# Sums of weights in DRAM: six accumulating transfers where there were sixteen, issued elsewhere

**Profile.** The page is one execution under the profiler, slowest core; times in us unless marked ns, Lnnn a source line. Parts: engine busy times, 40 slices in busy tenths (PEclk is TensorE's granted clock), DMA queues, the critical chain, the costliest instruction groups (busy, mean ns, idle before and its releaser), DMA issues.

```text
span 734.3 us, 12636 instructions
## 1 busy us (share of the span) xinstructions
PE 705.7 (96%) x4451; PEld 625.0 (85%) x4451; DVE 543.8 (74%) x774; ACT 405.6 (55%) x786; POOL 395.0 (54%) x411
## 2 busy tenths in 40 slices
PE   8999999999999999999898999599999999999998
PEld 6787667767767768999897989599999999999998
DVE  6238878878778885778875995957899478876684
ACT  6226656556566674454353443356676488775541
POOL 5953634534443657997858984826674246542000
PEclk9999999999999999999899999999999999999999
DMA  8637747746655304443666544616643569999413
GB/s 294 182 105 210 174 105 172 165 117 157 157 142 123 91 17 140 158 144 116 187 161 141 119 85 117 148 44 171 165 116 92 175 179 223 184 244 229 141 29 129
DMA packets 68813, 107.37 MB, mean 146 GB/s; under 512 B 15360, under 2 KB 47616, under 8 KB 67328
## 3 DMA queue, kind: packets, MB, share of 16 engines
q1 hardware_dynamic: 51072, 80.80, 38.5%
q0 software_dynamic: 9472, 21.00, 15.6%
q10 hardware_dynamic: 8208, 4.77, 2.3%
HBM read 68.71 MB, written 22.59 MB: 124 GB/s over the span
## 4 chain that ended last, share of the span: by engine, by line
PE 58%; POOL 11%; DVE 10%; issue 8%; DMA 8%; ACT 3%; SPq 1%; ACTq 0%; POOLq 0%; DVEq 0%
PE ps L1663 10%; PE ps L1665 10%; PE ps L1664 10%; PE ps L1789 8%; PE ps L1775 8%; PE ps L1763 5%; PE ps L1765 4%; DMA w_sum<-in_wq 3%; DMA sum_in<-w_sum 3%; POOL b_lo L731 2%; DVE pair L1521 2%; POOL mix L778 2%; DVE g_lo L1527 2%; DVE part L1502 2%; POOL f_lo L809 1%
## 5 line engine op out<-in xcount | busy, mean ns | idle before, releaser
L731 POOL TENSOR_TENSOR b_lo<-stage,b_hi 128x512 fp32r<-128x512 f32 x66 | 88.3, 1338 | 81.3 <-ACT b_hi L1053 81.3
L1381 DVE TENSOR_REDUCE neg_max<-ps 128x1 f32<-128x768 f32 x96 | 91.2, 951 | 23.2 <-PE ps L1765 23.0
L958 ACT ACTIVATE probs<-ps,neg_max 128x768 f32<-128x768 f32 x96 | 86.7, 903 | 31.8 <-DVE neg_max L1381 31.1
L1663 PE MATMUL ps<-b_hi,o_hi 128*128 128x256 f32 x336 | 95.3, 284 | 0.9 <-DVE o_lo L1539 0.9
L1665 PE MATMUL ps<-b_hi,o_lo 128*128 128x256 f32 x336 | 95.0, 283 | 0.0
L1664 PE MATMUL ps<-b_lo,o_hi 128*128 128x256 f32 x336 | 95.0, 283 | 0.0
L1775 PEld LDWEIGHTS ps<-ident,probs 128*128 128x128 f32 x576 | 65.2, 140 | 17.7 <-issue 8.3
L1775 PE MATMUL ps<-ident,probs 128*128 128x128 f32 x576 | 78.1, 276 | 0.0
L1452 DVE COPY probs_t<-ps 128x512 f32<-128x512 f32 x96 | 64.0, 682 | 16.7 <-PE ps L1775 16.3
L1502 DVE TENSOR_TENSOR part<-part,ps 128x384 f32<-128x384 f32 x96 | 52.3, 547 | 27.5 <-PE ps L1665 18.7
L1539 DVE TENSOR_TENSOR o_lo<-pair,o_hi 128x768 fp32r<-128x768 f32 x56 | 55.2, 996 | 21.8 <-ACT o_hi L1177 21.7
(11 more groups left out here) (142 smaller groups left out, 1968.4 us busy)
## 6 DMA issues: line engine op xcount, KB each, us to landing
qk_ops<-qk_split SPq DMA_DIRECT2D x32, 384.0 KB, 5.7
pair<-pair POOLq DMA_DIRECT2D x32, 384.0 KB, 6.4
stage<-in_w SPq DMA_DIRECT2D x46, 256.0 KB, 3.8
stage<-w_sum SPq DMA_DIRECT2D x32, 256.0 KB, 2.8
stage<-in_wq SPq DMA_DIRECT2D x28, 256.0 KB, 3.3
qk_raw<-in_qk SPq DMA_DIRECT2D x16, 384.0 KB, 4.8
qk_ops<-qk_split SPq DMA_DIRECT2D x32, 192.0 KB, 5.1
sum_in<-w_sum SPq DMA_DIRECT2D x16, 384.0 KB, 3.7
```

Of the source, the lines that this page charges most:

```text
L731: nc.gpsimd.tensor_tensor(b_lo[n % 2][:, cols], stage[n % 2][:, cols], b_hi[n % 2][:, cols].bitcast(F32), ALU.subtract).then_inc(s_lo[half ...
L958: nc.scalar.activation(probs[g % PROBS][:].rearrange("p (a b) -> p a b", a=2), scores[g % 2], ACT.Exp, bias=neg_max[:, g:g + 1], scale=1.0 ...
L1381: nc.vector.tensor_reduce(neg_max[:, g:g + 1], scores[g % 2], AX.XY, ALU.max, negate=True).then_inc(s_max, 1)
L1663: nc.tensor.matmul(psum, w_hi, m_hi, start=start, stop=False, skip_group_check=read_between)
```

**Old kernel.**

| | before |
|---|---|
| time, median of three | 737.1 us |
| time of the profiled execution | 736.22 us |
| its span in the trace | 734.3 us |
| TensorE busy | 705.7 us (96%) |
| VectorE busy | 543.8 us (74%) |
| ScalarE busy | 405.6 us (55%) |
| GpSimd busy | 395.0 us (54%) |
| the DMA queue of GpSimd's transfers (q0) | 9472 packets, 21.00 MB, 15.6% of 16 engines |
| read from and written to DRAM | 68.71 MB and 22.59 MB |

**Reference program.**

```python
def _attn_ref(q, k, v, centroids):
    ...
    mask = q_assign[:, :, :, None] == k_assign[:, :, None, :]
    scores = scale * np.matmul(q, k.transpose(0, 1, 3, 2))
    scores = np.where(mask, scores, -1000000000.0)
    ...
    return np.matmul(attn, v).astype(np.float32)

def _moe_ref(x, w1, w2, w3, w_out):      # x is 1536 x 512
    a = x @ w1
    b = x @ w2
    h = a * b @ w3
    return (h @ w_out).astype(np.float32)

def _moe2_ref(x, w_in, w_out):           # w_in is 512 x 2048
    h = x @ w_in
    relu6 = np.clip(h + 3.0, 0.0, 6.0)
    g = h * relu6 / 6.0
    return (g @ w_out).astype(np.float32)
```

**Change tried.** The fifth plane of `w_sum`, a copy of `wq[0]`, is gone, and where it was read (`w_sum[3:5]`, second half of a wide block) two transfers now read `w_sum[3]` and `wq[0]`. The copies are sixteen pieces of 256 KB for each half: three after each of the first six loads of the first wide stage for half 0, two after each load of the second wide stage for half 1. Before, they were fourteen pieces of 256 KB in the first wide stage and eleven of 512 KB at its end. The additions of a half were eight issues of 512 KB each (four, two and two) and are three issues of 2, 1 and 1 MB.

| additions | before | after |
|---|---|---|
| half 0, first | down stage 0, steps 6, 8, 10, 12 | wide stage 0, step 6 |
| half 0, second | wide stage 1, step 1 (two) | down stage 0, step 7 |
| half 0, third | wide stage 1, step 3 (two) | down stage 0, step 13 |
| half 1, first | wide stage 1, steps 4 to 7 | down stage 1, step 7 |
| half 1, second | down stage 1, step 3 (two) | down stage 1, step 13 |
| half 1, third | down stage 1, step 9 (two) | wide stage 2, step 2 |

```diff
-SMALL_COPIES = [(k, 0, 2 * part, 2) for k in (0, 1, 2, 4) for part in range(4)][:14]
-LARGE_COPIES = [(4, 0, 4, 4), (3, 0, 0, 4), (3, 0, 4, 4)] + [(k, 1, 4 * part, 4) for k in range(4) for part in range(2)]
-COPIES, ADDS = (16 * 17, 16 * 8), (16 * 4, 16 * 2, 16 * 2)
+COPY_PIECES = [[(k, h, 2 * part) for k in range(4) for part in range(4)] for h in range(2)]
...
+                        if kind == "wide" and half:
+                            sp.dma_start(into[:, 0, :], w_sum[3, 0, of % STEPS]).then_inc(s_stage[1][n % 2], 16)
+                            sp.dma_start(into[:, 1, :], wq[0, 0, of % STEPS]).then_inc(s_stage[1][n % 2], 16)
+                            continue
                         if kind == "wide":
-                            source = w_sum[3:5, 0, of % STEPS] if half else wq[2:4, 0, of % STEPS]
+                            source = wq[2:4, 0, of % STEPS]
...
-            def copy_piece(k, h, first, tiles):
-                at = slice(first, first + tiles)
-                sp.dma_start(w_sum[k, h, at], wq[(1, 2, 2, 3, 0)[k], h, at]).then_inc(s_copied[h], 16)
+            def copy_pieces(h, first, last):
+                for k, _, f in COPY_PIECES[h][first:last]:
+                    sp.dma_start(w_sum[k, h, f:f + 2], wq[(1, 2, 2, 3)[k], h, f:f + 2]).then_inc(s_copied[h], 16)
...
                 load_next(n)
                 f = n - (WIDE_FIRST[0] + 2)
-                if f < STEPS - 1:
-                    copy_piece(*SMALL_COPIES[2 * f])
-                    copy_piece(*SMALL_COPIES[2 * f + 1])
-                if n == WIDE_FIRST[1] + 1:
-                    for i, piece in enumerate(LARGE_COPIES):
-                        sp.wait_ge(s_down, i + 1)
-                        copy_piece(*piece)
+                if f < 6:
+                    copy_pieces(0, 3 * f, 3 * f + 3)
+                f = n - (WIDE_FIRST[1] + 2)
+                if 0 <= f < STEPS:
+                    copy_pieces(1, 2 * f, 2 * f + 2)
...
-            def add_first(h, piece):
-                if not piece:
-                    pool.wait_ge(s_copied[h], COPIES[h])
-                at = slice(2 * piece, 2 * piece + 2)
-                add_piece((slice(0, 2), h, at), wq[0:2, h, at], s_added[h][0])
...
+            def add_sums(h, k):
+                if k:
+                    pool.wait_ge(s_added[h], 16 * k)
+                else:
+                    pool.wait_ge(s_copied[h], 16 * len(COPY_PIECES[h]))
+                into, source = ((slice(0, 2), wq[0:2, h]), (2, w_sum[0, h]), (3, w_sum[2, h]))[k]
+                nc.gpsimd.dma_start(w_sum[into, h], source, accum_op=ALU.add, max_dma_last_dim=8192).then_inc(s_added[h], 16)
...
-                    if q == 1 and f == 1:
-                        add_second(0)
-                    if q == 1 and f == 3:
-                        add_third(0)
-                    if q == 1 and f >= 4:
-                        add_first(1, f - 4)
+                    if q == 0 and f == STEPS - 2:
+                        add_sums(0, 0)
+                    if q == 2 and f == 2:
+                        add_sums(1, 2)
...
-                    if q == 0 and i in (6, 8, 10, 12):
-                        add_first(0, i // 2 - 3)
-                    if q == 1 and i == 3:
-                        add_second(1)
-                    if q == 1 and i == 9:
-                        add_third(1)
+                    if i in (7, 13):
+                        add_sums(q, i // 13 + 1 - q)
```

More of the change, by code:

```diff
@@ L366, in program @@
         kept = nc.dram_tensor("kept", (2, 3, P, 2 * QUAD), F32, kind="Internal").ap()
-        w_sum = nc.dram_tensor("w_sum", (5, 2, STEPS, P, QUAD), F32, kind="Internal").ap()
+        w_sum = nc.dram_tensor("w_sum", (4, 2, STEPS, P, QUAD), F32, kind="Internal").ap()
         recip_rows = nc.dram_tensor("recip_rows", (2, 2 * HALF), F32, kind="Internal").ap()
@@ L406, in program @@
         s_copied, s_sum_in = [sem(f"w_sum_copied{h}") for h in range(2)], [sem(f"sum_in{i}_in") for i in range(2)]
-        s_added = [[sem(f"w_sum_added{h}{k}") for k in range(3)] for h in range(2)]
+        s_added = [sem(f"w_sum_added{h}") for h in range(2)]
         s_gsum, s_take, s_take_act, s_merge = [sem(f"gated_sums_ready{f}") for f in range(STEPS)], sem("out_parts_by_dve"), sem("out_parts_by_act"), sem("out_parts_merged")
@@ L456, in sums_ready, with stage_loads @@
             return 2 * g + 2 if g < LATE else LATE + g + 1
-        def stage_loads(n):
-            return 16 * (GATE0 // SETS + (n - GATE0) // 2 + 1)
+        def stage_loads(n, half):
+            twice = [k for k in (*range(WIDE_FIRST[2], WIDE_FIRST[2] + STEPS), *range(WIDE_FIRST[3], WIDE_FIRST[3] + STEPS))
+                     if half and k <= n and k % 2 == n % 2]
+            return 16 * (GATE0 // SETS + (n - GATE0) // 2 + 1 + len(twice))
         def wait_block_free(eng, n, half):
@@ L618, in _ @@
                 if n == WIDE_FIRST[2]:
-                    for k in range(3):
-                        sp.wait_ge(s_added[0][k], ADDS[k])
+                    sp.wait_ge(s_added[0], 48)
                 if n == OUT_FIRST[0]:
-                    for k in range(3):
-                        sp.wait_ge(s_added[1][k], ADDS[k])
+                    sp.wait_ge(s_added[1], 48)
                 if n == OUT_FIRST[1] + 3:
@@ L736, in weight_sums @@
                 raw = stage[n % 2]
-                pool.wait_ge(s_stage[0][n % 2], stage_loads(n))
-                pool.wait_ge(s_stage[1][n % 2], stage_loads(n))
+                pool.wait_ge(s_stage[0][n % 2], stage_loads(n, 0))
+                pool.wait_ge(s_stage[1][n % 2], stage_loads(n, 1))
                 if g == 0:
@@ L840, in _ @@
                 mix_parts(0, "attention", s + 5)
-            def add_piece(into, source, done):
-                nc.gpsimd.dma_start(w_sum[into], source, accum_op=ALU.add, max_dma_last_dim=8192).then_inc(done, 16)
-            def add_first(h, piece):
-                if not piece:
-                    pool.wait_ge(s_copied[h], COPIES[h])
-                at = slice(2 * piece, 2 * piece + 2)
-                add_piece((slice(0, 2), h, at), wq[0:2, h, at], s_added[h][0])
[L850 to L858, removed]
+            def add_sums(h, k):
[5 more added lines that the diff above has]
+                nc.gpsimd.dma_start(w_sum[into, h], source, accum_op=ALU.add, max_dma_last_dim=8192).then_inc(s_added[h], 16)
             def add_gated(f, into, source):
@@ L1051, in block_high_next @@
                 cols = A22 if half and WIDE_FIRST[0] <= n < WIDE_FIRST[2] else halves[half]
-                act.wait_ge(s_stage[half][n % 2], stage_loads(n))
+                act.wait_ge(s_stage[half][n % 2], stage_loads(n, half))
                 nc.scalar.copy(b_hi[n % 2][:, cols], stage[n % 2][:, cols]).then_inc(s_hi[half], 1)
```

**Predicted.** It took TensorE as the bound, never idle in the wide and down stages before 345 us, then idle 17.4 us in three windows. Giving back 5 and 4 us, 9 in all, it predicted 728 us, between 720 and 737.

**After the run.** Slower: a run takes 13.1% more time than it did.

The changed kernel took 836.1 us, the median of four executions (832.68 to 836.71), against 738.3 us for the kernel before, measured beside it. The ratio is 1.131 (95% interval 1.1253 to 1.1368), 98 us slower, where 728 was forecast. The profiled execution has a span of 830.9 us.

A forecast was written before the change was run, and what follows sets the result against it.

The forecast's parts named there:

- the size of the big addition: First addition of each half, now 2 MB: 52 us at 12.9 us for 512 KB, 28 us at 7.1.
- GpSimd's wait at step 13 of the second down stage: Strongest way to a slower kernel: wait of 15 us or more, late third-wide-stage blocks, 743 us; slower given 0.09.
- the 17.4 us of idle time: TensorE idle 3.3, 5.8 and 8.3 us in three windows after 345 us, blamed on the sixteen additions issued near or in them.
- issues cost GpSimd time: Second wide stage: GpSimd busy 44.6 of 50 us, each issue takes time; ten issues leave its program.
- the 9 us: Sum given back: 5 of 5.8 us in the second wide stage, 4 of 8.3 in the last window, none in the first.
- The load of sum_in: Bandwidth cost: it took 20.07 us against 3.7, issued behind a first-addition piece of the second half; ScalarE and TensorE waited.
- VectorE's long subtractions: VectorE cost: one subtraction, g_lo, held it 10.68 us from just after GpSimd had issued two additions.
- The 5.8 us of the second wide stage: TensorE's idle time there, of which 5 us were to come back as every addition leaves that stage.
- the forecast of no gain: First down stage, 3.3 us idle: with two issues for four, nothing was counted.
- copy of 2 MB: Among the transfers: a copy of this size was said to go with the change.

**Why the prediction was wrong.**

**The main cause.** The first addition of each half covers two planes of weights, and the two planes are the slowest dimension of its access pattern. Such a transfer ran on two of the sixteen DMA engines: its queue showed 12.8% of sixteen while it ran. In the kernel before there were four of 512 KB, and four such pieces together keep up to eight engines busy (51.2% of sixteen, measured with the four issued back to back). The change makes them one of 2 MB, which took 83.9 us to land, while a one-plane addition of 1 MB, which used all engines, took 8.1. GpSimd waited 53.6 and 76.1 us for it in its ordered list, and TensorE stood idle 114.9 us behind those waits. With only the order of the dimensions turned, so that 128 rows come first and the planes second, the same 2 MB in one issue landed in 14.5 us and the kernel took 717.8 us in place of 836.1. Merging the four into one in the kernel before, with all its places kept, took 846.2 us.

**The step that failed** is the size of the big addition. The prediction said that 2 MB take 52 us at worst, from 12.9 us for 512 KB, and 28 us from 7.1. Both went by bytes alone; 83.9 us were measured. The 7.1 us belong to one-plane additions, which use all engines, and say nothing about the two-plane ones. The 12.9 us are a median over pieces that overlap and count on one semaphore, so it need not be how long one piece takes: three pieces issued back to back even read 4.2 us, where 64 packets at 0.63 us on two engines need 20. The row to go by was the longest piece of the chain in the kernel before, from the last of four pieces to its landing, and the question to ask was how many engines one piece uses:

```profile
367.95 25.46 DMA w_sum<-in_wq
```

**The danger was seen, with its price too low.** The prediction named GpSimd's wait at step 13 of the second down stage as the way to a slower kernel, 15 us of wait and 743 us, and gave slower 9%. The 15 us fit its lower figure, 28 us, less the 13 us between issue and wait. By its own worst figure, 52 us, against 28 and 13 us of room in the two halves, the waits would have been 24 and 39 us; it did not carry that through. The mechanism was right, the size five times too small, and the first half's wait (53.6 us) was left out. The room was 30 and 9 us as measured.

**Where the 17.4 us of idle time came from.** The prediction put TensorE's idle time of the kernel before down to the places and the number of its additions, and gave back 9 us for moving and merging them. The engines that each addition used were the larger part. Cutting the two-plane additions by plane in the kernel before, at the old places and with eight more issues, gave 0.9839 of its time (12 us) and brought the 17.4 us down to 7.5. The changed places and copies with two-plane pieces of 512 KB gave 0.9977, nothing. That issues cost GpSimd time was no large term, since 24 issues ran faster than 16. With the dimensions turned, the changed kernel runs at 0.9792 and, measured again, 0.9766 of the kernel before (15 to 17 us). That is not the 9 us come true: most of it is the shape. The kernel before with its additions by plane runs at 0.9839, the changed kernel with its own by plane at 0.9815, each inside the other's interval, so a gain from this change's places is not shown. Other places do give more: with half 0's later additions in the second wide stage and half 1's first at step 13 or step 2 of the second down stage it was 0.9653 and 0.9664, clear of both.

**What held.** The load of sum_in was slow because of the addition in flight with it: with the additions cut by plane and nothing moved, no such load took over 7.4 us where one had taken 20.07. VectorE's long subtractions do come with the issues: one group of three took 8.56 us with an addition issued in it and 3.95 us without additions. The 5.8 us of the second wide stage do come back: with the dimensions turned TensorE is busy 50.0 of 50 us from 385 to 435 us. But the reason given, that no addition is issued there any more, is too broad. With two one-plane additions issued in that stage it was busy 49.9 us, and with the old places and all additions one plane wide 47.0 against 44.2. In the first down stage the forecast of no gain held with the dimensions turned (3.5 us of idle time, 3.3 before); in the changed kernel itself that window is the first hole. The prediction's "copy of 2 MB" that goes is 1 MB (the queue of SyncE's transfers moved 79.75 MB in place of 80.80); it was no term of the sum.

**What stays open.** Why a subtraction is held across several of GpSimd's instructions, and only after an issue, was not tried by itself. That the steps 2 and 13 avoid it because GpSimd stands idle behind the issue fits both runs, but the place in the stage changed with it.

**What to carry to other kernels.**

Before merging transfers, look at the outermost dimension of the merged pattern and at the share of the sixteen engines that its queue shows: a leading dimension of 2 cost 118 us here, and turning it behind the rows cost two lines. A slice that is one unbroken stretch of memory had no such trouble (one plane, eight tiles: all sixteen engines). Time a transfer by a row where it has its semaphore to itself. Then place it by what stands behind it: an addition behind which GpSimd stood idle, and beside which no load was waited for longer than about 2 us, was nearly free (712 to 713 us against 710.6 us with none).

**What the runs showed of the hardware.**

- Packets of 8 KB of an accumulating transfer took 0.63 us each on their engine with two and with four engines at work (130 packets in 40 us at 12.8% of sixteen, 125 in 20 us at 24.6%) and 0.69 us with fifteen (217 in 10 us at 93.7%); the time of a transfer went by packets per engine. 2 MB landed in 83.9 us on two engines and 14.5 us on nearly all.
- Behind an issue of such a transfer in GpSimd's busy stretches, one subtraction of VectorE took 5.13 us where its kind takes 0.55 to 1.65 us in that stage in the kernel without additions; with GpSimd idle soon after the issue, none was over 3. The Trainium skill, "SBUF — State Buffer", section "SBUF: two separate sides", says that a VectorE instruction with two inputs in SBUF and a GpSimd instruction that reads SBUF exclude each other for the length of an instruction. The subtraction has two such inputs, which agrees; that it lasts over four of GpSimd's instructions goes beyond the page.
- A load of sum_in of 384 KB took 20.07 us beside two-engine additions in the kernel before, and at most 7.4 us with these additions by plane at the same places. Beside an addition of 2 MB on all engines one such load cost a wait of 8.4 us.
